# Attention and two mixture stages in one kernel: the first chunk's RMS root applied after its products, its input kept on chip

### What does this kernel compute?

```python
# 1. windowed attention; q, k, v are (4, 8, 576, 64)
scores = (1.0 / np.sqrt(D)) * np.matmul(q, k.transpose(0, 1, 3, 2))
rel = pos[:, None] - pos[None, :]
scores = np.where((rel >= 0) & (rel < 64), scores, -1e9)
attn = softmax(scores); attn_out = np.matmul(attn, v)
x = attn_out.transpose(0, 2, 1, 3).reshape(2304, 512)
# 2. gated MLP, d_ff = 1536
rms = np.sqrt(np.mean(x * x, axis=-1, keepdims=True) + 1e-06)
xn = x / rms * rms_g
g = xn @ w_gate
silu = g * (1.0 / (1.0 + np.exp(-g)))
x = (silu * (xn @ w_val)) @ w_out
# 3. each token goes to one of 8 experts by argmax(x @ w_gate2):
out[mask] = gate_w[mask, None] * (np.maximum(x[mask] @ w1[e], 0.0) @ w2[e])
```

### What does the change do?

- The attention output of units 0 to 3 for the first 384 tokens is copied by ScalarE straight into `xc0` on chip; only the other 192 tokens of these units are stored to DRAM, and the read-back of the first chunk is gone.
- The first chunk's x is scaled by the weight vector alone before it is split. Its root is taken at the end of attention, and VectorE multiplies the gate and the value products of the 12 slices by it, in place. The root in pair 6, with its sums, diagonal and spreading, is gone.
- Weight strips 0 and 1 are loaded beside attention; the third strip is loaded behind it, after the first part of the output weights. ScalarE, no longer GpSimd, rounds that first part of the output weights.
- In each unit the value load is issued after the first of three key loads, no longer after the third.
- The loops of attention on TensorE, ScalarE and VectorE are no longer split at pair 6.

```diff
-MS_PAIR = 6
-SUMS_JOB, INVERSE_JOB, DIAG_JOB, SPREAD_JOB = 0, 1, 2, 4
 ONEHOT_AT, RANK_AT = 6, 9
 ROUTE = 15
 RANKS_USED = 8
-EARLY_HALVES = UNITS // 2 - 2
+EARLY_HALVES = 4
+KEPT = PAIRS // 2
+SUMS_BANK = 1
...
+        first_rrms = Region(odd_at + 4 * (KD - 1) * CH).take("first_rrms", CH)
...
+            def store_rest(n, u):
+                sp.wait_ge(o_copied, done(n + 1))
+                sp.dma_start(xT_rows[n, :, CH:S], xo[u][:, CH:S]).then_inc(xT_out[u], 16)
...
-            def unit(n, u, q=True, k=True, half=None):
-                store_xT(n - 2, u)
+            def unit(n, u, q=True, k=True, half=None, store=store_xT):
+                store(n - 2, u)
                 if q:
                     load_q(n + 3, 1 - u)
                 if k:
-                    load_keys(n + 2, u)
+                    load_k(n + 2, u, 0)
                 load_v(n, u)
+                if k:
+                    load_keys(n + 2, u, range(1, JOBS))
                 if half is not None:
                     load_half(half, u)
 
-            def pair_of_units(pair):
+            for pair in range(1, KEPT + 1):
+                for u in range(2):
+                    unit(2 * pair + u, u, half=pair - 1, store=store_rest)
+            with sp.Fori(KEPT + 1, EARLY_HALVES + 1) as pair:
                 for u in range(2):
                     unit(2 * pair + u, u, half=pair - 1)
-
-            with sp.Fori(1, PAIRS) as pair:
-                pair_of_units(pair)
+            with sp.Fori(EARLY_HALVES + 1, UNITS // 2 - 2) as pair:
+                for u in range(2):
+                    unit(2 * pair + u, u)
             for u in range(2):
-                sp.wait_ge(xT_out[u], 16 * (PAIRS // 2) + 16)
-            load_chunk(0, xc0)
-            with sp.Fori(PAIRS, EARLY_HALVES) as pair:
-                pair_of_units(pair)
-            for u in range(2):
-                unit(2 * EARLY_HALVES + u, u, q=u == 0, half=EARLY_HALVES - 1)
+                unit(UNITS - 4 + u, u, q=u == 0)
             for u in range(2):
                 unit(UNITS - 2 + u, u, q=False, k=False)
             load_wo(0)
+            load_strip(2)
             load_wo(1)
             store_xT(UNITS - 2, 0)
             load_strip(3)
...
             def split_wo(m):
                 raw_, hi, lo = (t.rearrange("p k d -> p (k d)")
                                 for t in (raw_out[m][:], Wo_hi[:, m * OQ:(m + 1) * OQ, :], Wo_lo[m][:]))
-                pool.wait_ge(wo_in[m], 16)
-                g.tensor_scalar(hi, raw_, 1.0, 1.0, ALU.mult, ALU.mult).then_inc(wo_split, 1)
+                if m > 0:
+                    pool.wait_ge(wo_in[m], 16)
+                    g.tensor_scalar(hi, raw_, 1.0, 1.0, ALU.mult, ALU.mult).then_inc(wo_split, 1)
                 pool.wait_ge(wo_split, 2 * m + 1)
                 g.tensor_tensor(lo, raw_, hi.bitcast(F32), ALU.subtract).then_inc(wo_split, 1)
 
             def scale_first(k):
-                pool.wait_ge(rrms_ready, done(1))
-                g.tensor_tensor(xc0[:, k, :], xc0[:, k, :], rms[:], ALU.mult).then_inc(xn_scaled, 1)
-                pool.wait_ge(xn_scaled, 2 * k + 1)
+                pool.wait_ge(sq_step, done(2 * KD - 1))
                 g.tensor_scalar(xc0[:, k, :], xc0[:, k, :], gvec[:, k:k + 1], 1.0, ALU.mult, ALU.mult).then_inc(xn_scaled, 1)
 
             def split_first(k):
-                pool.wait_ge(xn_scaled, 2 * k + 2)
+                pool.wait_ge(xn_scaled, k + 1)
                 g.tensor_scalar(xn_hi[0][:, k, :], xc0[:, k, :], 1.0, 1.0, ALU.mult, ALU.mult).then_inc(xn_rounded, 1)
                 pool.wait_ge(xn_rounded, k + 1)
                 g.tensor_tensor(xn_lo[0][:, k, :], xc0[:, k, :], xn_hi[0][:, k, :].bitcast(F32), ALU.subtract).then_inc(xn_ready, 1)
 
             def square(c, xc, ks=range(KD)):
-                pool.wait_ge(xc_in, 16 * c + 16)
+                if isinstance(c, int) and c == 0:
+                    pool.wait_ge(o_copied, done(PAIRS))
+                else:
+                    pool.wait_ge(xc_in, 16 * c)
...
-            strip_at = {7: 0, 8: 1, 12: 2, 13: 3}
-            square_at = {10: (0, 1), 11: (2, 3)}
-            scale_at = {14: (0, 1), 15: (2, 3)}
+            strip_at = {7: 0, 8: 1, 11: 2, 12: 3}
+            square_at = {9: (0, 1), 10: (2, 3)}
+            scale_at = {14: range(KD)}
...
             for m in (6, 7):
                 split_strip(m)
+            pool.wait_ge(rrms_ready, done(1))
+            pool.wait_ge(silu_ready, done(1))
             square(1, xraw[1])
...
-            def copy_o(n, u, stored):
+            def copy_o(n, u, stored, kept=False):
 
                 act.wait_ge(o_ready, done(n + 1))
                 act.wait_ge(xT_out[u], stored)
-                nc.scalar.activation(xo[u][:], ps[:, O_BANK:O_BANK + 2, :].rearrange("p a c -> p (a c)")[:, 0:S],
-                                     ACT.Copy).then_inc(o_copied, 1)
+                o = ps[:, O_BANK:O_BANK + 2, :].rearrange("p a c -> p (a c)")
+                if kept:
+                    act.wait_ge(tables, 1)
+                    nc.scalar.activation(xc0[:, n, :], o[:, 0:CH], ACT.Copy)
+                rest = slice(CH if kept else 0, S)
+                nc.scalar.activation(xo[u][:, rest], o[:, rest], ACT.Copy).then_inc(o_copied, 1)
...
-            def root_first():
-                act.wait_ge(misc_ready, done(1))
-                nc.scalar.activation(sq[:, 0:TPC], ps[:, MISC, 0:TPC], ACT.Sqrt, bias=eps[:],
-                                     scale=1.0 / D).then_inc(misc_read, 1)
-
-            def copy_first_roots():
-                act.wait_ge(first_spread, 1)
-                nc.scalar.activation(rms[:], ps[:, MISC, 0:CH], ACT.Copy).then_inc(rrms_ready, 1)
...
+            for pair in range(1, KEPT + 1):
+                pair_of_units(pair, True)
+            with act.Fori(KEPT + 1, UNITS // 2) as pair:
                 pair_of_units(pair)
 
-            def root(c):
+            def root(c, bank=MISC):
                 act.wait_ge(misc_ready, done(c + 1))
                 act.wait_ge(xn_ready, done(KD * c))
-                nc.scalar.activation(rms[:], ps[:, MISC, 0:CH], ACT.Sqrt, bias=eps[:],
...
+                nc.scalar.activation(rms[:], ps[:, bank, 0:CH], ACT.Sqrt, bias=eps[:],
                                      scale=1.0 / D).then_inc(misc_read, 1)
 
-            def sigmoid(c, f):
-                act.wait_ge(g_ready, done(KF * c + f + 1))
+            def sigmoid(c, f, first=False):
+                act.wait_ge(*((g_scaled, f + 1) if first else (g_ready, done(KF * c + f + 1))))
                 act.wait_ge(silu_ready, done(KF * c + f))
-                nc.scalar.activation(sig[:], ps[:, G_BANK + f % 2, 0:CH], ACT.Sigmoid).then_inc(sig_ready, 1)
+                nc.scalar.activation((sq if first and f == 0 else sig)[:], ps[:, G_BANK + f % 2, 0:CH], ACT.Sigmoid).then_inc(sig_ready, 1)
...
+            root(0, SUMS_BANK)
             copy_o(UNITS - 2, 0, 8 * UNITS)
             move_pt(UNITS - 1, 1)
+            act.wait_ge(wo_in[0], 16)
+            nc.scalar.activation(Wo_hi[:, 0:OQ, :].rearrange("p k d -> p (k d)"), raw_out[0][:].rearrange("p k d -> p (k d)"),
+                                 ACT.Copy).then_inc(wo_split, 1)
+            sigmoid(0, 0, True)
             copy_o(UNITS - 1, 1, 8 * UNITS)
...
-            def mean_squares(c):
+            def mean_squares(c, bank=MISC):
                 pe.wait_ge(sq_step, done((2 * KD - 1) * (c + 1)))
                 pe.wait_ge(misc_read, done(c))
                 pe.wait_ge(onehot_ready, done(c - 1))
-                nc.tensor.matmul(ps[:, MISC, 0:CH], ones_r[:].bitcast(F32), ssq[:], start=True, stop=True).then_inc(misc_ready, 1)
-
-
-            def token_mean_squares():
-
-                pe.wait_ge(sq_step, done(2 * KD - 1))
-                pe.wait_ge(p_ready, done(STEPS * MS_PAIR * 2 // UNITS - 1))
-                for t in range(TPC):
-                    last = nc.tensor.matmul(ps[:, MISC, t:t + 1], ssq[:, t * P:(t + 1) * P], ones_r[:, 0:1].bitcast(F32),
-                                            start=True, stop=True)
-                last.then_inc(misc_ready, 1)
-
-            def spread_first_roots():
-
-                pe.wait_ge(first_diag, 1)
-                pe.wait_ge(p_ready, done(STEPS * MS_PAIR * 2 // UNITS + 2))
-                nc.tensor.matmul(ps[:, MISC, 0:CH], ones_r[:].bitcast(F32), ssq[:], start=True, stop=True).then_inc(first_spread, 1)
+                nc.tensor.matmul(ps[:, bank, 0:CH], ones_r[:].bitcast(F32), ssq[:], start=True, stop=True).then_inc(misc_ready, 1)
...
+                if first and f == SUMS_BANK:
+                    pe.wait_ge(misc_read, done(1))
...
                 half_gate(c, 0, par, *gv_weights[0], range(0, 1))
+                pe.wait_ge(exp_ready, done(STEPS - 1))
+                mean_squares(0, SUMS_BANK)
                 weights_T(UNITS - 1, 1, 0)
                 half_gate(c, 0, par, *gv_weights[0], range(1, 2))
...
```

(100 more changed lines are left out.)

### What did one profiled run look like?

One profiled execution on the slowest core, in us unless ns is written; L12 is line 12 of the kernel. 1 busy time (PEld: TensorE's weight loads), 2 busy tenths in 40 slices (PEclk: granted clock), 3 DMA queues, 4 the chain that ended last, 5 costly groups with the idle time before them and its releaser, 6 DMA issues.

```text
span 829.6 us, 15214 instructions
## 1 busy us (share of the span) xinstructions
PE 810.2 (98%) x4809; PEld 729.5 (88%) x4810; DVE 475.9 (57%) x978; ACT 291.9 (35%) x649; POOL 211.8 (26%) x187
## 2 busy tenths in 40 slices
PE   7889999999999999999999999999999999999996
PEld 7888889999999999999999999998888888888875
DVE  7778532547676764876476767726225545564352
ACT  6779512221212122112213123433415435443331
POOL 4466899303003000300030000051831111110101
PEclk9999999999999999999999999999999999999999
DMA  6999870020002000200200012225354644655100
GB/s 209 310 329 291 296 292 1 0 77 1 1 1 77 1 0 2 77 1 1 77 1 0 1 39 102 102 61 216 121 176 152 212 154 152 237 181 208 53 14 26
DMA packets 40371, 88.18 MB, mean 106 GB/s; under 512 B 4142, under 2 KB 13614, under 8 KB 39792
## 3 DMA queue, kind: packets, MB, share of 16 engines
q1 hardware_dynamic: 36128, 76.98, 27.0%
q0 software_dynamic: 3360, 10.23, 3.5%
q10 hardware_dynamic: 816, 0.12, 0.1%
HBM read 73.16 MB, written 14.94 MB: 106 GB/s over the span
## 4 chain that ended last, share of the span: by engine, by line
PE 89%; DMA 3%; issue 2%; ACT 2%; DVE 2%; SPq 1%; POOL 1%; ACTq 0%; DVEq 0%; POOLq 0%
PE ps L1011 27%; PE ps L1009 27%; PE ps L1010 27%; PE ps L1148 2%; DMA vt<-vW 2%; PE ps L937 1%; PE ps L1070 1%; PE ps L972 1%; ACT pr L705 1%; DMA raw_out<-w_out 1%; SPq L374 1%; POOL Wo_lo L552 1%; PE ps L1186 0%; DVE nmax L1274 0%; PE ps L931 0%
## 5 line engine op out<-in xcount | busy, mean ns | idle before, releaser
L1009 PE MATMUL ps<-xn_hi,GV_hi 128*128 128x384 f32 x576 | 195.8, 340 | 0.4 <-POOL xn_lo L564 0.4
L1011 PE MATMUL ps<-xn_hi,GV_lo 128*128 128x384 f32 x576 | 193.3, 336 | 0.0
L1010 PE MATMUL ps<-xn_lo,GV_hi 128*128 128x384 f32 x576 | 193.0, 335 | 0.0
L1009 PEld LDWEIGHTS ps<-xn_hi,GV_hi 128*128 128x128 f32 x576 | 108.2, 188 | 4.4 <-POOL xn_lo L564 1.0
L1010 PEld LDWEIGHTS ps<-xn_lo,GV_hi 128*128 128x128 f32 x576 | 108.2, 188 | 3.3
L1011 PEld LDWEIGHTS ps<-xn_hi,GV_lo 128*128 128x128 f32 x576 | 108.1, 188 | 0.0
L1386 DVE CUSTOM_DVE_ANT_0 ps<-ysb,wrb 128x512 f32<-128x512 f32 x120 | 92.9, 774 | 6.0 <-ACT ysb L776 1.0
L763 ACT ACTIVATE sig<-ps 128x384 f32<-128x384 f32 x72 | 35.4, 492 | 169.0 <-PE ps L1011 169.0
L769 ACT ACTIVATE h_hi<-ps 128x384 fp32r<-128x384 f32 x72 | 35.4, 492 | 164.7 <-DVE ps L1356 164.7
L1011 PE MATMUL ps<-Wo_hi,h_lo 128*128 128x512 f32 x216 | 85.5, 396 | 0.0
L1010 PE MATMUL ps<-Wo_lo,h_hi 128*128 128x512 f32 x216 | 85.3, 395 | 0.0
(11 more groups left out here) (177 smaller groups left out, 1378.1 us busy)
## 6 DMA issues: line engine op xcount, KB each, us to landing
EW_raw<-w SPq DMA_DIRECT2D x32, 1024.0 KB, 6.2
vt<-vW SPq DMA_DIRECT2D x16, 512.0 KB, 4.9
xT_rows<-xo SPq DMA_DIRECT2D x16, 288.0 KB, 4.0
y_rows<-ysb SPq DMA_DIRECT2D x6, 768.0 KB, 4.1
kt<-kT SPq DMA_DIRECT2D x47, 96.0 KB, 3.4
qraw<-qT SPq DMA_DIRECT2D x15, 288.0 KB, 3.8
xraw<-xT_rows SPq DMA_DIRECT2D x5, 768.0 KB, 5.5
raw_out<-w_out SPq DMA_DIRECT2D x3, 1024.0 KB, 7.6
```

The lines of the kernel that those rows point to most:

```text
L1009: nc.tensor.matmul(out, a_hi, b_hi, start=start, stop=False)
L1010: nc.tensor.matmul(out, a_hi, b_lo, start=False, stop=False)
L1011: return nc.tensor.matmul(out, a_lo, b_hi, start=False, stop=stop)
```

### How fast was the old version?

| What | Value |
|---|---|
| Time, median of 3 runs | 830.08 us (829.95 to 831.39) |
| The profiled execution's own time | 831.51 us |
| Its span in the profile | 829.6 us |
| PE (TensorE) busy | 810.2 us, 98% |
| DVE (VectorE) busy | 475.9 us, 57% |
| ACT (ScalarE) busy | 291.9 us, 35% |
| POOL (GpSimd) busy | 211.8 us, 26% |
| DMA | 88.18 MB, mean 106 GB/s |
| Landing of a value load (`vt`, 512 KB), from issue | 4.9 us, median of 16 |
| Landing of an output weight load (`raw_out`, 1024 KB) | 7.6 us, median of 3 |

### Did it help?

Run time went down by 1.2%.

The changed kernel takes 821.70 us (median of 4 runs, 820.60 to 822.71) beside 830.74 us for the kernel before (median of 4). The ratio is 0.9879, with a 95% interval of 0.9839 to 0.9919, or about 10 us less; the medians differ by 9.0 us. Timed a second time, against other runs of before, the ratio was 0.9884 (0.9866 to 0.9902).

The account below looks back on a forecast made before the run. Attention was taken as paced partly by transfers, its waits running through value loads and the early root. Two thirds of 6.9 us, 4.6, less 0.4 at the seam gave 4.2 us, hence 825.9 us, range 822.3 to 828.9.

Parts of the forecast that it names:

- Attention is paced by value loads: Attention, 0 to about 88 us: paced partly by transfers, the chain of waits running through value loads into the value products.
- its line on a value load that took 6.14 us to land: Attention's chain of waits: one value load of 6.14 us leads straight into the value products.
- A unit at its floor takes 4.99 us: Attention: a unit with only TensorE in its chain takes 4.99 us, against 5.71 and 5.87 us in the two stretches.
- The two stretches that the forecast had summed: Attention, units 2 to 8 and 9 to 12: 4.3 and 2.6 us gained at the floor, 6.9 us in all.
- I count two thirds of it, as other waits will take part: Attention: of the 6.9 us gained at the floor only 4.6 us is counted, other waits taking part of it.
- Stretches put at nothing without a reason: Attention outside units 2 to 8 and 9 to 12: the forecast's sum counted no gain there.
- 4.8 us of traffic removed: Attention: reading back and storing the first chunk, 0.77 MB each, goes away, about 4.8 us of traffic at 320 GB/s.
- The root with its table switch is in the chain: Attention, units 9 to 12: 5.87 us a unit, with the root and its 1.28 us table switch in the chain.
- 0.4 us more at the seam: Seam between attention and dense stage: 0.4 us charged for root, 24 VectorE multiplies and part of the output weights' rounding.
- The way to slower that the forecast named: Seam: ScalarE waits for output weights before the first sigmoid, output products start 5 us late, 832 us; slower given 0.06.

### Why the forecast had the direction right and the size wrong

**What made the kernel faster.** TensorE no longer waits in attention. In the kernel before it waited 7.0 us there between 14 and 90 us, 4.0 of them before value products that waited for late value loads or (1.4 us) for what the profile does not name, 1.5 for ScalarE behind the root's table loads, and 1.2 for a key load. In the changed kernel's recorded execution it waited for nothing. The last value products of attention start at 90.15 us, before at 98.83 us, 8.7 us earlier; at the first output rows of the dense stage the lead is 8.2 us. The whole kernel gained 8.6 to 9.0 us at the same granted clock, and 9 to 10 us by the medians and ratios of all runs. The main cause is that SyncE issued value loads too late: with the value load put back behind three key loads, all else as changed, the kernel took 825.8 us against 821.7 to 822.9, and the stretch from the value products of unit 0 to those of unit 10 ("ten units") 55.3 us against 49.7. The second cause is the early root: with every part but the root the kernel took 826.9 us.

**"Attention is paced by value loads": right in the main.** The chain of before went through them, and ten units fell from 55.0 to 49.7 us. One of the stalls, 1.2 us between units 7 and 8, was a key load behind the read-back of x, which the forecast did not see: its line on a value load that took 6.14 us to land covers the same time.

**"A unit at its floor takes 4.99 us": right.** It was 4.91 us. The two stretches that the forecast had summed (units 2 to 8 and 9 to 12) were to give 6.9 us at the floor and gave (59.49 - 25.23) - (54.25 - 24.34) = 4.35 and (82.01 - 64.41) - (74.05 - 59.16) = 2.71 us, 7.1 in all.

**"I count two thirds of it, as other waits will take part": this step failed.** No other wait came. The discount rested on no row. Between 20 and 60 us of the changed kernel VectorE is busy for 35.3 and ScalarE for 35.5 of 40 us, GpSimd for 28, so each kept up with TensorE without stopping it. The discount took away 2.3 us that were there.

**Stretches put at nothing without a reason: the second step that failed.** Units 0 to 2 had the same stall (10.92 against 9.82 us, 1.1 us), and unit 12 to 13 was slowed as well (5.45 against 4.92). There GpSimd, in order, laid out the last queries behind scaling by the late root, and TensorE waited 0.3 us for them. With units 13 to 15 (0.2 us) these make 1.8 us that the forecast had not counted. The expert stage gave another 0.7 to 1.2 us (last section). Put together: 7.1 and 1.8 us, less 0.2 for a later start and 0.5 at the seam, are the lead of 8.2 us, and with the expert stage some 9 us, where the forecast had 4.2.

**"4.8 us of traffic removed": listed beside the order as a cause, and mostly not one.** With x stored in full and read back again the changed kernel took 822.5 and 821.9 us in its executions at a granted clock of 0.998, against 820.6 to 821.0 without: 1.2 us, nearly all of it one key load that landed late behind the read-back. With x kept on chip alone in the kernel before it took 830.0 us against 831.9. What the value loads needed was an early place in the queue, and after that fewer loads around it: loading the third weight strip beside attention again cost the changed kernel 1.2 to 1.5 us.

**"The root with its table switch is in the chain": right, and not additive.** Taking away the two switches alone gave nothing (831.2 us against 831.9), as the value load of the same unit was 1.56 us late behind them. By the ratios the root moved alone gave 2.0 us and the loads alone, with the root left in pair 6, 4.6 us (ratio 0.9945), 6.6 in sum; both together gave about 10 us. Part of the difference is not the root's: both of these kernels issue the loads of units 2 to 5 in a loop on SyncE, and the changed kernel with that loop gained 7.4 us (823.5 us). The rest is the step from unit 10 to unit 11, which took 7.12 us before, 6.82 with the root moved alone, 7.11 with the loads alone, and 4.92 with both. The Trainium skill, "ScalarE: Activation LUTs", section "What ACT_TABLE_LOAD costs", gives about 1283 ns for one load of a table; the trace agrees, with 1.28 us. What it cost the kernel was decided by what else was late.

**"0.4 us more at the seam": right in one recorded execution, too low in another.** The lead shrinks from 8.7 us at the last value products to 8.2 us at the first copies of output rows, so 0.5 us. In the second recorded execution of the same kernel the way from the last value products to these copies took 79.65 us, against 78.83 in the first and 78.33 before, so the seam cost 1.3 us. The way to slower that the forecast named, ScalarE's wait for the output weights ahead of the first sigmoid, exists: ScalarE stood for 0.99 us in the one and 1.82 in the other, and TensorE then waited 0.5 and 1.4 us for the weights' low part, against 0.6 us before. The 24 multiplies on VectorE stand with other small changes in 13.8 us more of its busy time (489.7 against 475.9); TensorE waited 0.3 us once for VectorE in the dense stage.

**Not foreseen: the clock behind the last dense chunk.** It explains 1.6 us between the two recorded executions (before, and first after). Over all runs it explains less: the mean granted clock of the kernel before was 0.9955 in 41 runs and that of the changed kernel 0.9966 in 10. Executions of the changed kernel at 0.998 and at 0.996 differ by 1.8 us, so 0.0011 is about 1 us by this estimate, the difference between the 9 us at the same clock and the 10 us by the ratio. Whether the change has a part in it is not shown; one recorded execution of a kernel with stalls had a fall in attention, behind such a stall (last section).

### What carries over to other kernels?

Where one queue issues both the stores of a unit and the loads of a later one, write the ring down (products, copy, store, the issues between, landing) and compare its period with the engine's own work; here it was 11.31 us for two units against 9.82. Moving the load that closes the ring ahead of loads that are not yet needed can then gain up to the issues it jumps, at every turn. Look at every wait in the stretch by name: one of those here was for another load, behind a large read, and the new order did nothing for it. Sum the whole stretch, and discount an estimate only by a row that shows the next limit. Two causes at one unit hide one another, so an experiment that removes one and gains nothing does not acquit it. Compare executions at the same granted clock before a difference of 1 or 2 us is read.

### What did the runs show of the hardware that was not expected?

Behind the last dense chunk TensorE runs a few small products (twelve that turn rows over, and 24 of 128x8 logits, 4.0 us together) between large ones. In some executions its granted clock falls to half right behind them, 0.50, which is 1.2 in place of 2.4 GHz, for some 3 to 4 us, although TensorE does not stand idle there. The same kernel does both. The windows of the changed kernel, 554 to 558 us, in two recorded executions (columns: window, length, busy us of PE, PEld, DVE, ACT and POOL, mean granted clock, DMA share, GB/s); first the one that took 820.60 us, then one that took 822.75 us:

```profile
554.00:558.00 4.00, 4.00 (x20) 3.33 (x19) 1.77 (x11) 1.61 (x3) 0.00 (x0) 1.00 1.02 403
```

```profile
554.00:558.00 4.00, 4.00 (x13) 3.18 (x13) 0.91 (x5) 0.22 (x1) 0.00 (x0) 0.57 1.02 410
```

Up to the last value products the two agree within 0.3 us (90.15 and 89.91 us). From the copies of the last chunk's rows to the end they take 272.05 and 273.68 us, so a fall costs 1.6 us. The other recorded executions bear this out. In the nine with the root at the seam, the last of these copies begins 271.0 to 271.1 us before the end in the five without a fall, and 272.7 us in the four with one. The recorded execution of before had a fall too:

```profile
560.00:566.00 6.00, 6.00 (x29) 5.08 (x30) 0.91 (x5) 1.50 (x2) 0.00 (x0) 0.72 1.02 396
```

A kernel's time can thus differ by 1.6 us with nothing in the kernel changed, and a single pair of profiles overstated this change: 11.0 us by the spans, 9 to 10 us by medians and ratios. The Trainium skill, "TensorE: Matmul & The Clock Gate", section "Part 1: The HAM clock gate", says of a kernel's first products that the number of slow ones differs between runs of one kernel. The traces show the like in the middle of a kernel, with a fall at this place in eight of the fourteen recorded executions. The clock can fall in attention too: in one execution of the kernel before with the value load ahead, it was 0.50 from 58 to 60 us, behind a wait of 1.6 us for a key load, and a unit of 4.91 us took 6.46.

The remaining 1.1 us of the spans' difference lies in the expert stage. TensorE waited 0.7 us there for a low part of expert weights in the recorded execution of before and not after. All five recorded kernels with the root in pair 6 have this wait, of 0.4 to 0.7 us, and the same stretch to the end is 0.7 to 1.2 us longer in them than in the nine others, like compared with like for the clock. So it goes with the root's place; what sets it stays open.

The issue of a transfer on SyncE took 0.52 to 0.59 us from one to the next in a loop with addresses from registers (three keys and a value load, 29.02 to 30.65 us), and 0.47 to 0.49 us written out (27.51 to 28.95 us). A unit has a store, a query, three keys, a value load and a half strip, so seven issues; by these figures they fill an estimated 3.3 to 4.1 us of the unit's 4.91.
